# Attention stage of a fused attention and feed-forward kernel: phi two pairs ahead, widened row weights, values before memory, zeros first

### Which function is being tuned?

```python
def _attn_ref(q, k, v, M_prev, z_prev, beta):        # B, H, S, D = 4, 8, 576, 64
    scores = np.matmul(q, k.transpose(0, 1, 3, 2)) / np.sqrt(D)
    scores = np.where(causal, -1e9, scores)
    a = np.exp(scores - scores.max(-1, keepdims=True))
    a /= a.sum(-1, keepdims=True) + 1e-09
    local = np.matmul(a, v)
    q_p = phi(q)                                     # phi(x) = where(x > 0, x, exp(x) - 1) + 1
    mem_ret = np.einsum('bhsd,bhde->bhse', q_p, M_prev)
    mem_norm = np.einsum('bhsd,bhd->bhs', q_p, z_prev)[..., None] + 1e-06
    g = 1 / (1 + np.exp(-beta))[None, :, None, None]
    return g * mem_ret / mem_norm + (1 - g) * local

x = attention output, laid out as 2304 tokens x 512
h = x @ moe_w_in                                     # 512 x 2048
x = np.where(h >= 1, h, np.where(h <= -1, 0, (h + 1) ** 2 / 4)) @ moe_w_out
h = x @ moe2_w_in
out = (h * sigmoid(h)) @ moe2_w_out
```

### What was edited?

- The Relu and Exp of phi are made for pair p + 2 beside pair p, with three buffers for the result, two for its input and a load queue order to match. The sums of phi for pair p + 1 come ahead of the weighing of pair p on GpSimd.
- GpSimd copies each row weight to 64 columns (`widen`); TensorE then turns them with four transposes and one product with the folded identity, where it had eight and two products on 64 columns each.
- The gate is multiplied into the memory matrix by GpSimd (`weigh_m`) and not into the norm; the 1e-6 is a 65th column of the product that is summed. The norm takes two steps of VectorE where it took four.
- The value products of the first key block come ahead of the memory product. The tail's transposes come ahead of the second half of the next pair's tail scores.
- Of the feed-forward weights, four of 16 blocks are split beside the pairs, where eight were; their loads are issued by SyncE and not by GpSimd.
- At the start TensorE multiplies a bank of zeros five times; the first scores no longer wait for the constants; ScalarE makes the high part of the first queries; the second pair's keys and queries are loaded earlier; in pair 0 the corner's turn comes behind the next pair's scores.

```diff
-    EARLY = 8
+    EARLY = 4
+    WARM = 5
...
-        phir = [sb(f"phir{i}", [P, NB, D], where=att) for i in range(2)]
+        mden = sb("mden", [P, 2, NB], where=att)
+        qn = [sb(f"qn{i}", [P, NB, D], where=att) for i in range(2)]
+        phie = [sb(f"phie{i}", [P, NB, D + 1], where=att) for i in range(2)]
+        phir = [sb(f"phir{i}", [P, NB, D], where=att) for i in range(3)]
...
+            def fetch(u):
+                if u >= 3:
+                    sp.wait_ge(w_split, u - 2)
+                dst, src = weight_part(u)
+                sp.dma_start(dst, src).then_inc(w_in[u // (2 * FC)][u % 3], 16)
+
...
             load_q(0)
             for e in range(2):
                 sp.dma_start(braw[e * D:(e + 1) * D], bN[e:e + 1, :].broadcast_to([D, 12])).then_inc(b_in, 16)
             load_n(0)
+            load_k(1)
+            load_q(1)
             load_z(0)
             load_v(0)
             load_m(0)
-            load_k(1)
-            load_q(1)
+            load_n(1)
+            fetch(0)
+            fetch(1)
             for p in range(NPAIR):
-                if p + 1 < NPAIR:
-                    load_n(p + 1)
                 if p + 2 < NPAIR:
+                    load_n(p + 2)
                     load_k(p + 2)
                     load_q(p + 2)
                 if p + 1 < NPAIR:
                     load_z(p + 1)
                     load_v(p + 1)
                     load_m(p + 1)
-
-
-            for u in range(2 * FC, 4 * FC):
-                sp.wait_ge(w_split, u - 2)
-                dst, src = weight_part(u)
-                sp.dma_start(dst, src).then_inc(w_in[1][u % 3], 16)
+                for u in parts_beside(p):
+                    fetch(u + 2)
+
+
+            for u in range(2 * EARLY + 2, 4 * FC):
+                fetch(u)
 
             def store(it, tile, m):
                 slot = (tile * SUB + m) % SLOTS
...
                 pool.wait_ge(q_in, 16 * (p + 1))
                 nc.gpsimd.tensor_copy(qhi[p % 2][:], qraw[:]).then_inc(hi_done, 1)
 
-            def phi_whole(p):
+            def phi_sums(p):
                 pool.wait_ge(phi_part, 2 * p + 2)
-                both, e = phir[p % 2], phie[p % 2]
-                nc.gpsimd.tensor_tensor(both[:], qn[:], both[:], ALU.add).then_inc(phi_sum, 1)
+                both = phir[p % 3]
+                nc.gpsimd.tensor_tensor(both[:], qn[p % 2][:], both[:], ALU.add).then_inc(phi_sum, 1)
                 pool.wait_ge(phi_sum, 2 * p + 1)
-                nc.gpsimd.tensor_tensor(both[:], both[:], e[:], ALU.add).then_inc(phi_sum, 1)
+                nc.gpsimd.tensor_tensor(both[:], both[:], phie[p % 2][:, :, 0:D], ALU.add).then_inc(phi_sum, 1)
+
+            def phi_times_z(p):
                 pool.wait_ge(phi_sum, 2 * p + 2)
                 pool.wait_ge(z_in, 32 * (p + 1))
-                nc.gpsimd.tensor_tensor(e[:], both[:], zb[:], ALU.mult).then_inc(phi_norm, 1)
+                nc.gpsimd.tensor_tensor(phie[p % 2][:, :, 0:D], phir[p % 3][:], zb[:], ALU.mult).then_inc(phi_norm, 1)
...
+            def weigh_m(p):
+                pool.wait_ge(m_in[p % 2], 16 * (p // 2 + 1))
+                kk = 2 * PAIRS + p % PAIRS
+                nc.gpsimd.tensor_tensor(mb[:, p % 2, :], mb[:, p % 2, :], gate[:, 0, kk:kk + 1].broadcast_to([P, P]),
+                                        ALU.mult).then_inc(v_done, 1)
+
+            def widen(p):
+                if p:
+                    pool.wait_ge(t_full, TURNS * p)
+                nc.gpsimd.tensor_copy(rwide[:, 2 * FULL:, :], rwt[:, 0, :].unsqueeze(2)
+                                      .broadcast_to([P, 2, D])).then_inc(row_wide, 1)
+                nc.gpsimd.tensor_copy(rwide[:, 0:2 * FULL, :], rw[:, 0, 0:2 * FULL].unsqueeze(2)
+                                      .broadcast_to([P, 2 * FULL, D])).then_inc(row_wide, 1)
+
...
-                if p + 2 < NPAIR:
+                if 0 < p < NPAIR - 1:
+                    phi_sums(p + 1)
+                if 0 < p < NPAIR - 2:
                     high_k(p + 2)
                     high_q(p + 2)
                 weigh(p)
+                widen(p)
+                if p == 0:
+                    phi_sums(1)
+                    high_k(2)
+                    high_q(2)
                 if p + 1 < NPAIR:
-                    phi_whole(p + 1)
+                    phi_times_z(p + 1)
                     weigh_v(p + 1)
+                    weigh_m(p + 1)
                 for u in parts_beside(p):
                     split_part(u)
             for u in range(2 * EARLY, 4 * FC):
...
         def _(act):
 
+            act.wait_ge(q_in, 16)
+            nc.scalar.copy(qhi[0][:], qraw[:]).then_inc(first_q, 1)
...
+
+                made_here = p + 2 if p else 1
                 empty_first(p)
-                if more:
-                    phi_part_1(p + 1)
+                if made_here < NPAIR:
+                    phi_part_1(made_here)
                 empty_main(p, T_M20, 2, 0)
-                if more:
-                    phi_part_2(p + 1)
+                if made_here < NPAIR:
...
+                if p == 0:
+                    phi_part_1(2)
+                    phi_part_2(2)
...
         @block.vector
         def _(dve):
+            nc.vector.memset(turned[:, 0, 0:BANK], 0.0).then_inc(zeros, 1)
             dve.sem_inc(x_free, 1)
 
             def low_k(p):
-                dve.wait_ge(hi_done, 2 * p + 1)
+                dve.wait_ge(hi_done, max(1, 2 * p))
                 nc.vector.tensor_tensor(klo[p % 2][:], kraw[:], khi[p % 2][:].bitcast(F32),
                                         ALU.subtract).then_inc(lo_done, 1)
 
             def low_q(p):
-                dve.wait_ge(hi_done, 2 * p + 2)
+                if p:
+                    dve.wait_ge(hi_done, 2 * p + 1)
+                else:
+                    dve.wait_ge(first_q, 1)
                 nc.vector.tensor_tensor(qlo[p % 2][:], qraw[:], qhi[p % 2][:].bitcast(F32),
                                         ALU.subtract).then_inc(lo_done, 1)
...
+                if (p, c) == (1, 4):
+                    dve.wait_ge(t_full, T_M20 + 1)
...
                 if step == 0:
                     dve.wait_ge(phi_norm, p + 1)
                     nc.vector.tensor_reduce(mden[:, 0], phie[p % 2][:], AX.X, ALU.add).then_inc(norm_step, 1)
-                    return
-                dve.wait_ge(norm_step, 4 * p + step)
-                if step == 1:
-                    nc.vector.tensor_scalar(mden[:, 1], mden[:, 0], 1e-6, None, ALU.add).then_inc(norm_step, 1)
-                elif step == 2:
-                    nc.vector.reciprocal(mden[:, 2], mden[:, 1]).then_inc(norm_step, 1)
                 else:
-                    nc.vector.tensor_tensor(mden[:, 3], mden[:, 2], gates[:, p % PAIRS, :],
-                                            ALU.mult).then_inc(norm_step, 1)
+                    dve.wait_ge(norm_step, 2 * p + 1)
+                    if p:
+                        dve.wait_ge(row_step, 4 * p - 1)
+                    nc.vector.reciprocal(mden[:, 1], mden[:, 0]).then_inc(norm_step, 1)
 
             def rows(p, step):
                 if step == 0:
...
+            for c in range(6):
                 maximum(0, c)
             low_k(1)
+            for c in range(6, NB):
+                maximum(0, c)
             low_q(1)
-            dve.wait_ge(made, 12)
+            dve.wait_ge(made, 14)
...
             def turn_rest(p):
                 room(p, T_REST)
                 pe.wait_ge(weighed, 2 * p + 2)
+                pe.wait_ge(row_wide, 2 * p + 1)
                 to = ring(T_REST)
                 nc.tensor.matmul(to[:, 0:D], phs[:, 2 * FULL:, :], sident[:], start=True, stop=True)
-                for e in range(2):
-                    last = nc.tensor.matmul(to[e * D:(e + 1) * D, D:P], rwt[:, 0, e:e + 1].broadcast_to([P, D]),
-                                            sident[:], start=True, stop=True)
+                last = nc.tensor.matmul(to[:, D:P], rwide[:, 2 * FULL:, :], sident[:], start=True, stop=True)
                 last.then_inc(t_full, 1)
 
             def turn_phi(p):
 
             def turn_row(p):
                 room(p, T_ROW)
+                pe.wait_ge(row_wide, 2 * p + 2)
                 for m in range(FULL):
-                    for e in range(2):
-                        last = nc.tensor.matmul(ring(T_ROW)[e * D:(e + 1) * D, m * P:(m + 1) * P],
-                                                rw[:, 0, 2 * m + e:2 * m + e + 1].broadcast_to([P, D]), ident[:],
-                                                start=True, stop=True)
+                    last = nc.tensor.transpose(ring(T_ROW)[:, m * P:(m + 1) * P], rwide[:, 2 * m:2 * m + 2, :],
+                                               ident[:])
                 last.then_inc(t_full, 1)
 
-            def memory(p):
-                pe.wait_ge(m_in[p % 2], 16 * (p // 2 + 1))
+            def value(p, j, c0, c1):
+                at = max(j * P, c0)
+                for e in range(2):
```

(130 more changed lines are left out.)

### What did one profiled run look like?

One profiled execution on the slowest core, in us unless ns is written; L12 is line 12 of the kernel. 1 busy time (PEld: TensorE's weight loads), 2 busy tenths in 40 slices (PEclk: granted clock), 3 DMA queues, 4 the chain that ended last, 5 costly groups with the idle time before them and its releaser, 6 DMA issues.

```text
span 1018.7 us, 16406 instructions
## 1 busy us (share of the span) xinstructions
PE 1004.4 (99%) x6256; PEld 922.5 (91%) x6256; DVE 494.6 (49%) x1063; ACT 413.3 (41%) x935; POOL 274.5 (27%) x276
## 2 busy tenths in 40 slices
PE   6999999999999999999999999999999999999998
PEld 5777777789999999999999999999999999999997
DVE  6999999856344444443544433323223233232222
ACT  5888888733233232332333553223223232232222
POOL 7999999878200000000000564000000000000000
PEclk8999999999999999999999999999999999999999
DMA  5555555322100000000000341000000000000000
GB/s 172 152 156 149 153 155 150 101 71 84 42 1 1 1 0 0 0 0 0 1 1 1 114 134 53 1 21 12 1 32 0 0 31 0 31 1 1 32 1 32
DMA packets 30204, 48.02 MB, mean 47 GB/s; under 512 B 3264, under 2 KB 13504, under 8 KB 30144
## 3 DMA queue, kind: packets, MB, share of 16 engines
q1 hardware_dynamic: 27584, 38.81, 12.6%
q0 software_dynamic: 2560, 8.39, 2.9%
HBM read 42.47 MB, written 4.72 MB: 46 GB/s over the span
## 4 chain that ended last, share of the span: by engine, by line
PE 98%; DVE 0%; DMA 0%; ACT 0%; issue 0%; POOL 0%; SPq 0%; POOLq 0%
PE ps L921 26%; PE ps L920 26%; PE ps L919 26%; PE ps L811 4%; PE ps L885 4%; PE ps L786 4%; PE ps L860 2%; PE ps L873 2%; PE ps L798 1%; PE ps L853 1%; PE ps L836 1%; PE ps L844 1%; PE ps L846 0%; DMA qraw<-in_qT 0%; DVE qlo L581 0%
## 5 line engine op out<-in xcount | busy, mean ns | idle before, releaser
L921 PE MATMUL ps<-xparts,W 128*128 128x384 f32 x768 | 257.8, 336 | 0.0
L919 PE MATMUL ps<-xparts,W 128*128 128x384 f32 x768 | 257.6, 335 | 0.0
L920 PE MATMUL ps<-xparts,W 128*128 128x384 f32 x768 | 257.2, 335 | 0.0
L725 DVE TENSOR_TENSOR glo<-act_t,ghi 128x384 fp32r<-128x384 f32 x192 | 110.9, 577 | 220.9 <-ACT ghi L512 220.9
L512 ACT CAST ghi<-act_t 128x384 fp32r<-128x384 f32 x192 | 98.7, 514 | 230.1 <-PE ps L921 211.7
L309 POOL TENSOR_TENSOR W<-stage,W 128x512 fp32r<-128x512 f32 x64 | 83.0, 1306 | 324.8 <-ACT W L558 321.7
L919 PEld LDWEIGHTS ps<-xparts,W 128*128 128x128 f32 x768 | 144.2, 188 | 4.2
L920 PEld LDWEIGHTS ps<-xparts,W 128*128 128x128 f32 x768 | 144.2, 188 | 4.1
L921 PEld LDWEIGHTS ps<-xparts,W 128*128 128x128 f32 x768 | 144.1, 188 | 0.0
L919 PE MATMUL ps<-ghi,W 128*128 128x384 f32 x384 | 128.3, 334 | 0.0
L920 PE MATMUL ps<-glo,W 128*128 128x384 f32 x384 | 128.3, 334 | 0.0
(11 more groups left out here) (104 smaller groups left out, 1377.0 us busy)
## 6 DMA issues: line engine op xcount, KB each, us to landing
qraw<-in_qT SPq DMA_DIRECT2D x16, 320.0 KB, 3.1
vn<-in_vN SPq DMA_DIRECT2D x16, 320.0 KB, 5.7
kraw<-in_kT SPq DMA_DIRECT2D x16, 288.0 KB, 2.8
qn<-in_qN SPq DMA_DIRECT2D x16, 288.0 KB, 3.1
zb<-in_zN SPq DMA_DIRECT2D x32, 144.0 KB, 3.6
out_x<-ostage SPq DMA_DIRECT2D x17, 256.0 KB, 2.0
stage<-in_moe_w_in POOLq DMA_DIRECT2D x16, 256.0 KB, 4.7
stage<-in_moe_w_out POOLq DMA_DIRECT2D x16, 256.0 KB, 3.8
```

The lines of the kernel that those rows point to most:

```text
L725: nc.vector.tensor_tensor(glo[:, f % SLOTS, :], a, ghi[:, f % SLOTS, :].bitcast(F32), ALU.subtract).then_inc(glo_done, 1)
L919: nc.tensor.matmul(dst, w_lo_, x_hi_, start=first, stop=False)
L920: nc.tensor.matmul(dst, w_hi_, x_lo_, start=False, stop=False)
L921: return nc.tensor.matmul(dst, w_hi_, x_hi_, start=False, stop=last)
```

### What were the times without the change?

| what | value |
|---|---|
| median of 3 runs | 1020.38 us (1020.25 to 1020.48) |
| the profiled execution's own time | 1020.54 us |
| its span | 1018.7 us |
| TensorE busy | 1004.4 us (99%) |
| VectorE busy | 494.6 us (49%) |
| ScalarE busy | 413.3 us (41%) |
| GpSimd busy | 274.5 us (27%) |
| TensorE's share of the chain that ended last | 98% |

### Faster or slower?

The edit hardly moved the run time (-0.31%).

The changed kernel takes 1017.34 us (median of 8 runs, 1016.97 to 1017.42) against 1020.38 us before, a ratio of 0.9969 with a 95% interval from 0.9961 to 0.9978: 3.0 us faster. The forecast was a gain of 11.6 us and a range of 1004.0 to 1013.5 us.

The account below looks back on a forecast made before the run. The prediction took TensorE to bound the kernel, with GpSimd and VectorE close behind. From 1020.4 us it took 9.6 us for 16 pairs and 2 us for the start, giving 1008.8 us, range 1004.0 to 1013.5 us.

Parts of the forecast that it names:

- 0.6 us for each of 16 pairs: Attention pairs: net saving on TensorE's own order of about 0.6 us a pair, 9.6 us in 16 pairs.
- 2 us at the start: Start of the kernel: zeros bringing full clock earlier, together with earlier loads, were put at 2 us gained.
- TensorE bounds the attention pairs: Attention pairs: TensorE busy 11.94 of 12 us, so shortening its own order shortens the kernel if GpSimd and VectorE lose work.
- GpSimd and VectorE lost work: Attention pairs: from 11.32 and 11.20 us busy of 12, both should stay under a pair of 11.8 us.
- The 24 weight parts behind attention: Feed-forward: no change expected, though GpSimd splits 24 parts instead of 16; in the slower case they stall the first tile 8 us.
- zeros at the start: Start: multiplying zeros should bring full clock earlier, as the clock is still 0.57 from 15 to 20 us.
- hold up the scores: Start: five banks of zeros delay the first scores, taking about 4.3 us at full clock and 8.6 us at half.
- the turn of the row weights: TensorE in each pair: 16 instructions of 1.02 us become four transposes of 0.44 us, saving about 0.55 us.
- the tail's turn: TensorE in each pair: one product in place of two for the tail's row weights may save 0.15 us, an estimate.
- what comes back: Each pair: some 0.1 us lost again where the value products wait for the next pair's score maxima on VectorE.
- Values ahead of memory: Each pair: value products ahead of memory add no work and cover ScalarE's eviction of phi, which would otherwise show.

### Why was the prediction wrong?

The time was forecast as 1008.8 us and is 1017.34. The forecast added up 0.6 us for each of 16 pairs (9.6 us) and 2 us at the start. The direction held, and so did several steps. TensorE bounds the attention pairs. GpSimd and VectorE lost work in spite of the copies: 10.64 and 10.39 us busy in 12 us, after 11.32 and 11.20. The 24 weight parts behind attention stalled nothing: from the first product of feed-forward to the end both kernels take 804.7 us. The gain of 3.0 us is made of 3.8 us in twelve steady pairs and 0.6 us behind the last, less 1.4 us that the start lost. Of the 8.5 us that are missing, 5.1 lie in the pairs and 3.4 at the start. The pairs are short because 0.40 us of each pair's saving comes back, where 0.1 us was forecast. The start is short because of five products of zeros, which are the costliest single edit found: without them the kernel takes 1014.05 us, 3.3 us less.

**The start: forecast 2 us gained, measured 1.4 us lost.** The forecast took the clock of the kernel before, 0.57 of full speed from 15 to 20 us, for a rise that had not ended, and zeros at the start were to bring it forward. But that kernel already ran at full speed at 12.22 us (six transposes in 0.83 us) and had lost it again by 16.7 us, behind waits of 1.99 and 0.74 us. Zeros ahead of everything did not prevent that. The forecast also saw that the five products would hold up the scores and put them at 4.3 to 8.6 us; they took 7.27 us. It failed in setting no price for this delay against the full clock. They ran until 8.7 us, while the first queries were ready at 6.1 us. What follows the first scores is VectorE's work (maxima and low parts), for which TensorE then stood 3.82 us, and behind that wait the clock was half again: granted 0.72 from 15 to 20 us, products of 0.42 us where they had taken 0.28 us. Without the zeros the scores began at 6.42 us at half speed, the products were at full speed by 10.5 us and stayed so, and the third pair's scores began at 29.45 us, against 33.20 with zeros and 31.44 before. That is 2.0 us ahead of the kernel before, as much as had been forecast for the start with zeros. Of the 3.75 us between 33.20 and 29.45, 2.26 us are the delay of the first scores; 1.36 us lie behind the second scores, where the clock stayed full. That second part is not the zeros' for certain, since in another kernel without zeros the clock fell again.

The Trainium skill, "TensorE: Matmul & The Clock Gate", in its part on the HAM clock gate, says that how many products run at the low clock changes from run to run of one kernel. The runs here agree: under the same zeros the first scores began at 8.68 us in one run and at 7.50 us in another that differs only behind them.

The turn of the corner block was moved behind the next scores in the first pair, a step that the prediction did not name. With it back in its old place the kernel took 1015.96 us, 1.4 us less, and two waits of TensorE behind ScalarE (0.30 and 0.87 us) were gone. But in the profiled run of that kernel the zeros happened to take 6.10 us in place of 7.27, so that its first scores began 1.18 us earlier; from there to the third pair's scores it gained only 0.27 us. With the zeros left out and one of VectorE's steps moved besides, the corner's old place added nothing that was seen. What it is worth stays open.

**The pairs: forecast 0.6 us each, measured 0.32 to 0.34.** The terms of the saving were nearly right: the turn of the row weights gave 0.45 us (1.02 to 0.57) where 0.55 was put down, and the tail's turn 0.13 us where it was 0.15. The turn of phi gave 0.21 us that had not been counted; 0.15 us of it comes from the new form of the row weights ahead of it, since phi's turn is as much longer with the old form alone put back. The term that was mis-sized is what comes back: 0.1 us was forecast, and 0.40 us was measured. Of this 0.18 us is the wait for VectorE's eighth maximum, which frees the PSUM bank that the summed products share; with the sixth maximum moved into a gap of VectorE the wait is gone, most pairs take 11.80 to 11.98 us, and the kernel 1015.61 us. The other 0.22 us were not foreseen at all: the first eight products on half the array's width take 1.19 us when they follow full-width transposes, and 0.97 us when they follow other half-width products. With the row weights turned in the old half-width form both costs vanish, and the pair is only 0.24 us longer (12.29 us), though its turns are some 0.7 us longer (2.26 us against 1.55). So the shorter turns were worth about a third of what they save on TensorE.

**Values ahead of memory.** The prediction held that the first value products cover ScalarE's eviction of phi. They do, but to little effect: with the memory product first again a pair takes 12.10 us in place of 12.05, and the kernel 1018.32 us. The value products could not start either until VectorE's maximum, which ends 0.1 us before that eviction. One wait was exchanged for another that ends at nearly the same moment. Whether the order is worth more once the maximum ends earlier was not run.

Left open: the pairs right behind the start take up to 12.4 us in several of these kernels before they settle (12.5 us with the old row turn). The traces show different waits there. Without zeros TensorE stood 0.33 us for the row weights that GpSimd widens. With the sixth maximum earlier VectorE's small steps of the row weights, slow beside GpSimd, stood in the chain. Neither was tried alone. Nor was what the phi of the third pair costs where ScalarE makes it at the end of the first (TensorE stood 0.62 us there).

### What carries over to other kernels?

When work is taken out ahead of a wait, look up when every condition of that wait is met: the saving goes only as far as the next latest of them, here a maximum on VectorE that had been met 0.6 us ahead of need (99.94 against 100.55 us) before the change. Before paying for a faster clock, check whether the kernel already had it and lost it: here it had, at 12.2 us, and the 2.26 us by which zeros delayed the first scores bought nothing that lasted. After such a change, compare the start moments of each stage in both traces: they split a small net result into a gain and a loss that a total hides. Do the same for each experiment: in the profiled run of one that gained 1.4 us, 1.18 us lay ahead of the edited place.

### What was not expected of the hardware?

- Going from full-width transposes to products on the two halves of the array costs 0.15 us without a wait (1.12 against 0.97 us for the same eight instructions) and 0.22 us behind a wait (1.19). Phi's four transposes took 0.59 us behind half-width products and 0.44 us behind a full-width one, with their bank empty in both.
- Full speed came without any zeros by 10.48 us, and stayed through an idle time of 2.75 us. In the changed kernel it fell behind one of 3.82 us. It also fell behind one of only 2.00 us, without zeros and with the earlier maximum and the corner's old place (granted 0.66 from 15 to 20 us). So neither the zeros nor the length of the wait decides it alone.
- VectorE's products of 9 and 4 columns take 0.17 and 0.16 us when GpSimd is idle, and took 0.55 and 0.62 us beside GpSimd's casts. "SBUF — State Buffer" of the Trainium skill, under "Who interferes with whom", states that a VectorE instruction with two SBUF inputs contends with a GpSimd instruction that reads SBUF; these rows agree.
